# Pooled attention and mixer on one core: K and Q laid out by the host, scores by matmuls on 64 rows

## The chip, the cores and the metric

The kernel runs on one core of a Trainium2 chip. The metric is the device time of one execution in microseconds (us). TensorE is PE in the profile (PEld is its weight load), VectorE is DVE, ScalarE is ACT, GpSimd is POOL, and SyncE (SP) issues the transfers.

## The reference

```python
# q, k, v: (4, 8, 1152, 64) float32
q_pool = q.reshape(B, H, 576, 2, 64).mean(axis=3)
scores = 64 ** -0.5 * q_pool @ k.transpose(0, 1, 3, 2)      # (B, H, 576, 1152)
attn = exp(scores - max(scores)); attn = attn / (sum(attn) + 1e-9)
x = (attn @ v).transpose(0, 2, 1, 3).reshape(B, 576, 512)
u = x + (x^T @ U @ V)^T                                     # U: (576, 32), V: (32, 576)
out = u + max(u @ w_ch1, 0) @ w_ch2                         # 512 -> 2048 -> 512
```

## The kernel before

There are two blocks of code. The first, "attention", works through 16 pairs of heads (A and B, 576 pooled queries each). The 1152 queries of a pair are nine tiles t = 0 to 8 of 128; tile 4 (`MIX`) holds 64 queries of A and 64 of B. The second block, the mixer, is not touched.

All matrix products use float32 values cut in two, a rounded part (hi) and the rest (lo), in the type fp32r. K is kept with its hi part on partitions 0 to 63 and its lo part on 64 to 127 (`kT`); Q stands twice, once on each half, as hi and as lo tensor (`qT`). So one product over 128 rows with `qT_hi` and one with `qT_lo` give all four cross products. For each tile, `scores` makes two such products for each of three key groups of 384 (`C3`), four in tile 4, into three PSUM banks (`ps_scores`, one buffer).

Each step of a pair's loop, called iteration t here, is written out by hand on each engine, which runs its own instructions in that order and waits on semaphores:

- PE: `scores` of tile t+1; three transposes of the probabilities of tile t-1 (`turn_probs`, group 2); three of tile t (group 0); half a window of the product with V (`values`, nine matmuls of 288 columns; none in iteration 4); three transposes that turn K or Q of the next pair (`prep`); three of tile t (group 1). In iteration 4 `turn_out` and in iteration 5 `turn_last` turn the previous pair's output (kept as hi sum over lo sum in `oT`) by nine float32 products with a doubled identity.
- DVE: the maximum of each score bank of tile t+1 (`row_max`) and of the three results; then three subtractions that give the lo part of the turned probabilities (`cut_probs`); the output times the inverse sums in `normalise` (iteration 4) and `normalise_last` (iteration 5).
- ACT: the hi parts of the turned probabilities, three a tile, with a copy of a `prep` bank between them; the exponentials of tile t+1 in two instructions (768 and 384 columns, `softmax`); a copy of a finished window in every other iteration (`copy_out`).
- POOL: hi and lo of the next K and V, the sum of the even and odd queries (`q_twice`), hi and lo of the turned Q.

`scores` of tile t+1 waits for the exponentials of tile t (`probs_head`, then `probs_ready`), since they read the bank that it writes.

Of the kernel before, what the change touches and what calls it, by code (L numbers as in the profile page):

```python
# [9 lines left out]
AX_X = mybir.AxisListType.X  # L10

# [4 lines left out]
def pooled_attention_mixer(  # L16
# [19 lines left out]
    B, H, S, D = q.shape  # L36
    SQ = S // 2
# [14 lines left out]
    RR = 2 * R  # L52
    assert 2 * RR == P
# [4 lines left out]
    QCOLS = (NQT + 1) * P  # L58

    def qcol(t):  # L60
        return t * P if t <= MIX else (t + 1) * P

    qf = q.rearrange("b h (s two) d -> (b h) s (two d)", two=2)
    kf = k.rearrange("b h (p t) d -> (b h) p t d", p=P)
    vf = v.rearrange("b h (p t) d -> (b h) p t d", p=P)

    with ExitStack() as whole:
# [5 lines left out]
        ident_twice = whole.enter_context(nc.sbuf_tensor("ident_twice", [P, D], F32))  # L73
# [5 lines left out]
        trio = [whole.enter_context(nc.psum_tensor(f"trio{n}", [P, 3, BANK], F32)) for n in range(2)]  # L79
        solo = [whole.enter_context(nc.psum_tensor(f"solo{n}", [P, BANK], F32)) for n in range(2)]  # L80
# [17 lines left out]
        with ExitStack() as ctx:  # L98
            def sb(name, shape, dt=F32):
                return ctx.enter_context(nc.sbuf_tensor(name, shape, dt))  # L100

            k_raw = [sb(f"k_raw{x}", [P, NKT, D]) for x in "AB"]
            v_raw = [sb(f"v_raw{x}", [P, NKT, D]) for x in "AB"]
            q_raw = sb("q_raw", [P, NQT, 2, D])
            k_parts = [sb(f"k_parts{x}", [P, NKT, 2, D], F32R) for x in "AB"]
            q_twice = sb("q_twice", [P, NQT, 2, D])
            kT = [sb(f"kT{x}", [P, S], F32R) for x in "AB"]
            qT = [sb(f"qT_{x}", [P, QCOLS], F32R) for x in ("hi", "lo")]
            qT_whole = sb("qT_whole", [P, C3])
# [3 lines left out]
            oT = sb("oT", [P, 2 * SQ])  # L113
            v_ab_raw = sb("v_ab_raw", [P, 2 * SQ])
            ones = sb("ones", [P, 1])
            part_max = sb("part_max", [P, NQT, 3])
# [4 lines left out]
            ps_scores, ps_probs = trio  # L121
            ps_out, ps_prep = solo
# [4 lines left out]
            zeros_set, ident_set = sem("zeros_set"), sem("ident_set")  # L127
            pool_step = sem("pool_step")
            k_cut_hi, v_cut_hi = sem("k_cut_hi"), sem("v_cut_hi")
            v_cut = [sem(f"v_cut{x}") for x in "AB"]  # L130
            k_cut = [sem(f"k_cut{x}") for x in "AB"]
            q_added = sem("q_added")
            prep_turned = sem("prep_turned")
            prep_done = sem("prep_done")

            q_hi, q_cut = sem("q_hi"), sem("q_cut")
# [7 lines left out]
            out_full, out_copied = sem("out_full"), sem("out_copied")  # L144
            x_turned, x_last = sem("x_turned"), sem("x_last")
            x_head, x_ready = sem("x_head"), sem("x_ready")
            first_hi = sem("first_hi")
# [6 lines left out]
            PREP = {3: ("A", 0), 4: ("A", 1), 5: ("q", 0), 6: ("A", 2), 7: ("q", 1), 8: ("B", 0),  # L154
                    0: ("B", 1), 1: ("B", 2), 2: ("q", 2)}
            BEFORE = -1
            AHEAD = 3
# [5 lines left out]
            def preps(i, t):  # L163

                return NQT * i + t + NQT - AHEAD

            SCORED = AHEAD + 4

            def prep_bank(i, t):

                if i is BEFORE and t < SCORED:
                    return [ps_probs[:, 0, :], ps_probs[:, 1, :], ps_probs[:, 2, :], ps_prep[:, :]][t - AHEAD]
                return ps_out[:, :] if i is BEFORE and t == SCORED else ps_prep[:, :]

            def q_source(bank, g):
                return bank[:, 0:C3] if g != 1 else bank[:, 0:C3].rearrange("p (a n) -> p a n", a=2)

            def q_halves(qt, g):

                if g == 0:  # L180
                    return qt[:, 0:C3]
                if g == 2:
                    return qt[:, qcol(6):qcol(6) + C3]
                gap = QCOLS - 2 * SQ
                mid = qt[:, C3:C3 + 2 * (C3 // 2 + gap)].rearrange("p (a n) -> p a n", a=2)
                return mid[:, :, 0:C3 // 2]

# [10 lines left out]
            def _(sp):  # L198
                def load_k(x, j):
                    sp.dma_start(k_raw[x][:, :, :], kf[bass.ds(j + PAIRS * x, 1)].rearrange("o p t d -> (o p) t d")  # L200
                                 ).then_inc(k_in[x], 16)

                def load_v(x, j):
                    sp.dma_start(v_raw[x][:, :, :], vf[bass.ds(j + PAIRS * x, 1)].rearrange("o p t d -> (o p) t d")
                                 ).then_inc(v_in[x], 16)

                def load_q(j):
                    a = qf[bass.ds(j, 1)].rearrange("o s e -> (o s) e")
                    b = qf[bass.ds(j + PAIRS, 1)].rearrange("o s e -> (o s) e")
                    raw = q_raw[:, :, :, :].rearrange("p t two d -> p t (two d)")  # L210
                    sp.dma_start(raw[:, 0:MIX, :], a[0:MIX * P, :].rearrange("(t p) e -> p t e", p=P)).then_inc(q_in, 16)
                    sp.dma_start(raw[0:HALF, MIX, :], a[MIX * P:SQ, :]).then_inc(q_in, 16)
                    sp.dma_start(raw[HALF:P, MIX, :], b[0:P - HALF, :]).then_inc(q_in, 16)
                    sp.dma_start(raw[:, MIX + 1:NQT, :],
                                 b[P - HALF:SQ, :].rearrange("(t p) e -> p t e", p=P)).then_inc(q_in, 16)
# [7 lines left out]
                def pair(i, first, last):  # L223
                    if last:
                        return
# [111 lines left out]
            def _(pe):  # L337
# [138 lines left out]
                for t in range(5, NQT):  # L476
                    mix_low(pe, 0, t)
# [501 lines left out]
```

## Time and profile before

| | |
|---|---|
| time, median of 3 runs | 1002.37 us (1001.62 to 1002.51) |
| profiled execution, span from first to last instruction | 999.7 us |
| its own time: span and what lies around it | some 2.7 us over the span, by the median |
| attention, about 10 to 554 us | PE busy 538.3 of 544.0 us |
| one steady pair of heads | 33.91 us |
| mixer, 569 to 1000 us | PE busy 426.7 of 431.0 us |

The times of this trace are read from the starts of instructions: a matmul's shown duration holds its passage through the array, which the next one overlaps, so the distance of two starts is what one costs in a stream. The granted clock of TensorE is 1.00 (of 2.4 GHz) from 10 us to the end.

### The profile page before, as it was taken

How to read it: one execution, taken by the hardware profiler on the slowest of the kernel's cores; microseconds unless marked ns; L12 is line 12 of the kernel's file. 1: busy time of each engine (PE TensorE's matmuls, PEld its weight loads, DVE VectorE, ACT ScalarE, POOL GpSimd, SP SyncE). 2: the span in 40 equal slices, each digit the busy share in tenths (PEclk: the TensorE clock that was granted, in tenths of full speed). 3: DMA queues.
4: the chain of work that ended last, by engine and by line, in shares of the span. 5: the costliest groups of instructions: out<-in, count | busy, mean ns of one | idle time of the engine just before them, and what ended most of it. 6: DMA issues, size and time to landing. Idle time of an engine off the chain costs nothing. (4 is left out here: it accounts for less than half of the span.)

```text
span 999.7 us, 18983 instructions
## 1 busy us (share of the span) xinstructions
PE 983.5 (98%) x6288; PEld 923.5 (92%) x6288; DVE 563.8 (56%) x1308; ACT 544.0 (54%) x1355; POOL 330.6 (33%) x263
## 2 busy tenths in 40 slices
PE   5999999999999999999999999999999999999998
PEld 4899999999999999999999679999899999999997
DVE  5888888888888888888888362122121221221211
ACT  5888888888888888888888244111111111111110
POOL 4555455545655464646353085100000000000000
PEclk9999999999999999999999999999999999999999
DMA  4120212021202111121110180000000100100000
GB/s 130 49 72 25 71 47 71 24 71 47 71 24 71 47 58 36 57 61 41 54 35 1 56 282 1 1 32 1 1 33 1 31 0 0 31 0 0 32 1 32
DMA packets 40347, 42.39 MB, mean 42 GB/s; under 512 B 5120, under 2 KB 27648, under 8 KB 40320
## 3 DMA queue, kind: packets, MB, share of 16 engines
q1 hardware_dynamic: 40320, 42.02, 13.7%
q8 instruction: 18, 0.29, 0.1%
q14 instruction: 9, 0.07, 0.0%
HBM read 37.29 MB, written 4.72 MB: 42 GB/s over the span
## 5 line engine op out<-in xcount | busy, mean ns | idle before, releaser
L566 DVE TENSOR_REDUCE part_max<-trio 128x1 f32<-128x384 f32 x432 | 217.3, 552 | 79.8 <-PE trio L379 72.9
L511 ACT ACTIVATE pT_hi<-trio 128x384 fp32r<-128x384 f32 x432 | 197.9, 493 | 76.7 <-PE trio L392 75.6
L577 DVE TENSOR_TENSOR pT_lo<-trio,pT_hi 128x384 fp32r<-128x384 f32 x432 | 214.3, 549 | 1.2 <-ACT pT_hi L511 1.2
L857 ACT ACTIVATE hT<-trio 128x384 fp32r<-128x384 f32 x96 | 47.3, 492 | 306.2 <-PE trio L759 306.2
L505 ACT ACTIVATE probs<-trio,neg_max 128x768 f32<-128x768 f32 (+1 forms) x288 | 211.3, 744 | 3.0 <-DVE neg_max L571 3.0
L913 DVE SCALAR_TENSOR_TENSOR hT<-trio,hT 128x384 fp32r<-128x384 f32 x96 | 53.5, 558 | 274.4 <-ACT hT L857 274.4
L392 PE MATMUL trio<-ident,probs 128*128 128x128 f32 x1296 | 188.4, 272 | 2.3 <-DVE pT_lo L577 2.3
L770 PE MATMUL trio<-w_hi,hT 128*128 128x512 f32 x576 | 179.1, 392 | 0.0
L392 PEld LDWEIGHTS trio<-ident,probs 128*128 128x128 f32 x1296 | 154.2, 140 | 8.6 <-issue 3.3
L759 PE MATMUL trio<-uT_hi,w_hi 128*128 128x384 f32 x384 | 131.1, 342 | 0.0
L759 PE MATMUL trio<-uT_lo,w_hi 128*128 128x384 f32 x384 | 129.4, 337 | 0.0
L759 PE MATMUL trio<-uT_hi,w_lo 128*128 128x384 f32 x384 | 128.8, 335 | 0.0
L770 PEld LDWEIGHTS trio<-w_hi,hT 128*128 128x128 f32 x576 | 106.8, 188 | 18.1
L770 PE MATMUL trio<-w_lo,hT 128*128 128x512 f32 x288 | 113.9, 395 | 0.0
L379 PE MATMUL trio<-kTA,qT_hi 128*128 128x384 f32 x240 | 88.5, 369 | 3.1 <-ACT probs L505 2.3
L379 PE MATMUL trio<-kTB,qT_hi 128*128 128x384 f32 x240 | 86.4, 360 | 0.4 <-ACT probs L505 0.3
L304 POOL TENSOR_TENSOR qT_hi<-qT_whole,ones 128x384 fp32r<-128x384 f32 x46 | 38.1, 829 | 147.1 <-ACT qT_whole L497 147.1
L379 PE MATMUL trio<-kTA,qT_lo 128*128 128x384 f32 x240 | 81.5, 339 | 0.0
L409 PE MATMUL solo<-pT_hi,v_partsB 128*128 128x288 f32 x288 | 81.4, 305 | 0.0
L409 PE MATMUL solo<-pT_hi,v_partsA 128*128 128x288 f32 x288 | 81.0, 304 | 0.0
L409 PE MATMUL solo<-pT_lo,v_partsA 128*128 128x288 f32 x288 | 81.0, 304 | 0.0
L379 PE MATMUL trio<-kTB,qT_lo 128*128 128x384 f32 x240 | 81.0, 337 | 0.0
(93 smaller groups left out, 1607.2 us busy)
## 6 DMA issues: line engine op xcount, KB each, us to landing
q_raw<-in_q_dram SPq DMA_DIRECT2D x32, 256.0 KB, 3.3
w_raw<-in_moe_w_ch_dram SPq DMA_DIRECT2D x16, 512.0 KB, 9.9
k_rawA<-in_k_dram SPq DMA_DIRECT2D x16, 288.0 KB, 3.5
k_rawB<-in_k_dram SPq DMA_DIRECT2D x16, 288.0 KB, 3.1
v_rawA<-in_v_dram SPq DMA_DIRECT2D x16, 288.0 KB, 2.8
v_rawB<-in_v_dram SPq DMA_DIRECT2D x16, 288.0 KB, 2.9
out_dram<-X SPq DMA_DIRECT2D x16, 256.0 KB, 2.1
q_raw<-in_q_dram SPq DMA_DIRECT2D x32, 32.0 KB, 3.0
```

The costliest lines, as they stand in the source:

```text
L304: nc.gpsimd.tensor_tensor(hi, whole_g, one.broadcast_to(list(hi.shape)), ALU.mult).then_inc(q_hi, 1)
L379: mm = pe.matmul(ps_scores[:, c, 0:C3], qT[part][:, col:col + P], kT[x][:, c * C3:(c + 1) * C3], start=(n == 0), stop=(n == 2 * len(parts) ...
L392: mm = pe.transpose(ps_probs[:, c, n * P:(n + 1) * P], probs[t % 3][:, kt * P:(kt + 1) * P], ident[:, :])
L409: mm = pe.matmul(ps_out[:, 0:WIN], v_parts[x][:, kt, :], pT[part][:, kt, w * WIN:(w + 1) * WIN], start=(kt == 0 and part == 0), stop=(kt = ...
L505: nc.scalar.activation(probs[t % 3][:, lo * C3:hi * C3].rearrange("p (c n) -> p c n", n=C3), ps_scores[:, lo:hi, 0:C3], ACT.Exp, bias=neg_ ...
L511: nc.scalar.activation(pT[0][:, 3 * c:3 * c + 3, t * P:(t + 1) * P], ps_probs[:, c, 0:C3].rearrange("p (n m) -> p n m", n=3), ACT.Copy).th ...
L566: nc.vector.tensor_reduce(part_max[:, t, c:c + 1], ps_scores[:, c, 0:C3], AX_X, ALU.max).then_inc(max_part, 1)
L577: nc.vector.tensor_tensor(pT[1][at], ps_probs[:, c, 0:C3].rearrange("p (n m) -> p n m", n=3), pT[0][at].bitcast(F32), ALU.subtract).then_i ...
L759: mm = pe.matmul(ps_h[:, f % 2, 0:C3], w1[a][:, dt, f * P:(f + 1) * P], uT[s][b][:, dt, :], start=(dt == 0 and n == 0), stop=(dt == ND - 1 ...
L770: mm = pe.matmul(ps_acc[:, n, :], hT[:, a, f % 2, n * P:(n + 1) * P], w2[b][:, f, :], start=(f == 0 and e == 0), stop=(f == NF - 1 and e = ...
L857: nc.scalar.activation(hT[:, 0, f % 2, :], ps_h[:, f % 2, 0:C3], ACT.Relu).then_inc(h_hi, 1)
L913: nc.vector.scalar_tensor_tensor(out=hT[:, 1, f % 2, :], in0=ps_h[:, f % 2, 0:C3], scalar=0.0, in1=hT[:, 0, f % 2, :].bitcast(F32), op0=AL ...
```

## The change

The host passes Q as (head, 64, even/odd, 576), K as (head, two key halves x 64, 576) and V as its tile stands in memory. Nothing of K and Q is turned on the chip any more. K now has the first 576 keys on partitions 0 to 63 and the others on 64 to 127, as a hi and a lo tensor; Q is loaded on both halves. A product over 64 rows serves one half of the keys, and three products (hi hi, lo hi, hi lo) take the place of four; the two halves write different banks.

```diff
+            k_raw = [sb(f"k_raw{x}", [P, SQ]) for x in "AB"]
...
+            kT = [[sb(f"kT{x}_{n}", [P, SQ], F32R) for n in ("hi", "lo")] for x in "AB"]
...
+            o_hi, o_lo = sb("o_hi", [P, OCOLS]), sb("o_lo", [P, OCOLS])
...
-            ps_scores, ps_probs = trio
-            ps_out, ps_prep = solo
+            ps_scores, ps_probs, ps_out = quad[0], quad[1][:, 0:3, :], quad[1][:, 3, :]
+            ps_x = ps_probs[:, 2, :]
@@ tensor: scores @@
-                    for c in range(3):
-                        if c == 2 and not first:
+                    for c in range(2):
+                        if c == 1 and not first:
                             pe.wait_ge(probs_ready, tiles(i, t))
...
-                            for part in range(2):
-                                mm = pe.matmul(ps_scores[:, c, 0:C3], qT[part][:, col:col + P],
-                                               kT[x][:, c * C3:(c + 1) * C3],
...
+                            for a, b in TERMS:
+                                for half in range(2):
+                                    at = slice(half * D, (half + 1) * D)
+                                    mm = pe.matmul(ps_scores[:, 2 * c + half, 0:WIN], qT[b][at, col:col + P],
+                                                   kT[x][a][at, c * WIN:(c + 1) * WIN],
@@ tensor: turn_probs, turn_out, turn_last, pair @@
+                    if c == 2 and t == 4 and not first:
+                        pe.wait_ge(x_head, i)
+                    if c == 2 and t == 5 and not first:
+                        pe.wait_ge(x_ready, i)
...
+                def turn_out(i, done):
+
+                    pe.wait_ge(o_added, i + 1)
+                    pe.wait_ge(pT_lo, done)
+                    for n in range(3):
+                        mm = pe.transpose(ps_x[:, n * P:(n + 1) * P], o_hi[:, (n + 1) * P:(n + 2) * P], ident[:, :])
...
+                def turn_last(i, done):
+
+                    pe.wait_ge(x_head, i + 1)
+                    pe.wait_ge(pT_lo, done)
+                    for n, at in enumerate((XB - 1, 0)):
+                        mm = pe.transpose(ps_x[:, n * P:(n + 1) * P], o_hi[:, at * P:(at + 1) * P], ident[:, :])
...
-                            prep(i, t)
...
+                        if t == 4 and not first:
+                            turn_out(i - 1, 3 * tiles(i, t))
+                        if t == 5 and not first:
+                            turn_last(i - 1, 3 * tiles(i, t))
@@ scalar: softmax, copy_out, pair @@
-                    for n, (lo, hi, done) in enumerate([(0, 2, probs_head), (2, 3, probs_ready)]):
...
+                    for n, done in enumerate([probs_head, probs_ready]):
...
+                                             ps_scores[:, 2 * n:2 * n + 2, 0:WIN], ACT.Exp, bias=neg_max[:, t:t + 1],
...
+                    nc.scalar.activation(o_hi[x * D:(x + 1) * D, o_span(x, w)], ps_out[0:D, 0:WIN], ACT.Copy)
+                    nc.scalar.activation(o_lo[x * D:(x + 1) * D, o_span(x, w)], ps_out[D:P, 0:WIN],
                                          ACT.Copy).then_inc(out_copied, 1)
...
-                            if t <= AHEAD or not last:
-                                prep(*before)
@@ vector: row_max, normalise, normalise_last @@
+                    for c in range(2):
+                        dve.wait_ge(scores_full, 2 * tiles(i, t) + c + 1)
+                        nc.vector.tensor_reduce(part_max[:, t, c:c + 1], ps_scores[:, 2 * c:2 * c + 2, 0:WIN], AX_XY,
...
+                    scaled(i, (0, P), 1, 3, 0, 0)
+                    scaled(i, (0, P), MIX + 1, 3, 0, 1).then_inc(x_head, 1)
...
+                    scaled(i, (0, HALF), MIX, 1, 0, 0)
+                    scaled(i, (0, P), NQT - 1, 1, 0, 1)
+                    scaled(i, (HALF, P), MIX, 1, 1, 1)
+                    scaled(i, (0, P), 0, 1, 1, 0).then_inc(x_ready, 1)
@@ gpsimd: rounded, add_out @@
+                def rounded(out, in_, scale=1.0):
+
+                    return nc.gpsimd.tensor_scalar(out, in_, scale, 1.0, ALU.mult, ALU.mult)
...
+                def add_out(j):
+
+                    pool.wait_ge(out_copied, 4 * j + 4)
+                    nc.gpsimd.tensor_tensor(o_hi[:, :], o_hi[:, :], o_lo[:, :], ALU.add).then_inc(o_added, 1)
```

`scaled` multiplies one piece of the turned output by the inverse sums (one `tensor_tensor`). The order on TensorE, around the start of the scores of tile 7 (end of iteration 5). Before, the rows are half a window's last matmul, the turn of Q, a transpose group and the scores:

```order
L409 MATMUL solo<-pT_hi,v_partsA 128x288
L352 MATMUL solo<-ident,q_twice 128x128 x3
L389 REGISTER_ALU
L392 MATMUL trio<-ident,probs 128x128 x3
L379 MATMUL trio<-kTB,qT_hi 128x384
L379 MATMUL trio<-kTB,qT_lo 128x384
```

With the change (`quad` is all of PSUM, `o_hi` the output before it is turned):

```order
L357 MATMUL quad<-pT_hi,v_partsA 128x288
L335 REGISTER_ALU
L342 MATMUL quad<-ident,probs 128x128 x3
L376 MATMUL quad<-ident,o_hi 128x128 x2
L312 REGISTER_ALU
L325 MATMUL quad<-kTB_hi,qT_hi 128x288 x2
L325 MATMUL quad<-kTB_lo,qT_hi 128x288 x2
L325 MATMUL quad<-kTB_hi,qT_lo 128x288 x2
```

The turn of Q is gone, two transposes of the output stand before the scores, and a key group has six matmuls (each row is a pair, one on each half of the partitions), for two groups.

On GpSimd, from the rounding of a pair's V of head A to the Q of the next pair's head A. Before:

```order
L289 TENSOR_TENSOR v_partsA<-v_rawA,v_partsA 128x9x64
L277 TENSOR_TENSOR k_partsA<-k_rawA,ones 128x9x64
L280 TENSOR_TENSOR k_partsA<-k_rawA,k_partsA 128x9x64
L271 TENSOR_TENSOR q_twice<-q_raw 128x1152
L304 TENSOR_TENSOR qT_hi<-qT_whole,ones 128x384
L306 TENSOR_TENSOR qT_lo<-qT_whole,qT_hi 128x384
```

With the change:

```order
L256 TENSOR_TENSOR v_partsA<-v_rawA,v_partsA 128x9x64
L262 TENSOR_TENSOR o_hi<-o_hi,o_lo 128x640
L221 TENSOR_SCALAR kTA_hi<-k_rawA 128x576
L233 TENSOR_TENSOR kTA_lo<-k_rawA,kTA_hi 128x576
L241 TENSOR_TENSOR q_sum<-q_raw 128x576
L221 TENSOR_SCALAR q_sum<-q_sum 128x576
L221 TENSOR_SCALAR qT_hi<-q_sum 128x576
L248 TENSOR_TENSOR qT_lo<-q_sum,qT_hi 128x576
```

The sum of the output's two parts now stands between V and K, and Q takes four instructions a head.

## Rows read from the trace of the kernel before

**Rows 1.** The page, busy time of an engine, its share, its instructions.

```profile
PE 983.5 (98%) x6288; PEld 923.5 (92%) x6288; DVE 563.8 (56%) x1308; ACT 544.0 (54%) x1355; POOL 330.6 (33%) x263
```

**Rows 2.** Windows, one pair: us, busy PE, PEld, DVE, ACT, POOL, clock, DMA, GB/s.

```profile
300.07:333.98 33.91, 33.91 (x262) 33.58 (x260) 28.71 (x71) 29.17 (x77) 18.32 (x17) 1.00 0.18 52
```

**Rows 3.** Timeline of PE, iteration 6: start us, duration us, line, output<-inputs.

```profile
307.95 0.42 PE L379 MATMUL trio<-kTB,qT_hi 128*128 128x384 f32 x1
308.21 0.33 PE L379 MATMUL trio<-kTB,qT_lo 128*128 128x384 f32 x1
...
309.10 0.81 PE L392 MATMUL trio<-ident,probs 128*128 128x128 f32 x6
309.67 0.38 PE L409 MATMUL solo<-pT_lo,v_partsA 128*128 128x288 f32 x1
309.89 0.30 PE L409 MATMUL solo<-pT_hi,v_partsA 128*128 128x288 f32 x1
...
310.94 0.49 PE L352 MATMUL solo<-ident,k_partsA 128*128 128x128 f32 x3
311.27 0.49 PE L392 MATMUL trio<-ident,probs 128*128 128x128 f32 x3
311.52 0.42 PE L379 MATMUL trio<-kTB,qT_hi 128*128 128x384 f32 x1
```

**Rows 4.** Timeline of all engines, first pair, where PE has no `values` yet.

```profile
14.53 0.44 PE L379 MATMUL trio<-kTA,qT_hi 128*128 128x384 f32 x1 [1.23 <-ACT probs L505]
14.81 0.34 PE L379 MATMUL trio<-kTA,qT_lo 128*128 128x384 f32 x1
...
15.19 1.49 DVE L566 TENSOR_REDUCE part_max<-trio 128x1 f32<-128x384 f32 x3 [1.74 <-PE trio L379]
...
16.90 0.90 ACT L505 ACTIVATE probs<-trio,neg_max 128x768 f32<-128x768 f32 x1 [0.20 <-DVE neg_max L571]
17.70 0.19 ACT L505 ACTIVATION_READ_ACCUMULATOR probs<-trio,neg_max 128x1 f32 x1
17.79 0.57 ACT L505 ACTIVATE probs<-trio,neg_max 128x384 f32<-128x384 f32 x1
17.94 0.44 PE L379 MATMUL trio<-kTA,qT_hi 128*128 128x384 f32 x1 [1.11 <-ACT probs L505]
```

**Rows 5.** Timeline of PE, starts of iterations 3, 4 and 5; iteration 4 again.

```profile
295.45 0.42 PE L379 MATMUL trio<-kTA,qT_hi 128*128 128x384 f32 x1
...
300.07 0.42 PE L379 MATMUL trio<-kTB,qT_hi 128*128 128x384 f32 x1
...
304.18 0.42 PE L379 MATMUL trio<-kTB,qT_hi 128*128 128x384 f32 x1
...
333.98 0.42 PE L379 MATMUL trio<-kTB,qT_hi 128*128 128x384 f32 x1
```

**Rows 6.** Timeline of weight loads, two that had nothing to wait for.

```profile
549.76 0.19 PEld L409 LDWEIGHTS solo<-pT_hi,v_partsA 128*128 128x128 f32 x1
549.87 0.19 PEld L409 LDWEIGHTS solo<-pT_lo,v_partsA 128*128 128x128 f32 x1
```

**Rows 7.** Groups by line and shape: busy us, mean ns of one, idle before.

```profile
L577 DVE TENSOR_TENSOR pT_lo<-trio,pT_hi 128x384 fp32r<-128x384 f32 x432 | 214.3, 549 | 1.2 <-ACT pT_hi L511 1.2
L271 POOL TENSOR_TENSOR q_twice<-q_raw 128x1152 f32<-128x1152 f32 x15 | 40.0, 2666 | 87.2 <-PE solo L352 87.2
L280 POOL TENSOR_TENSOR k_partsB<-k_rawB,k_partsB 128x576 fp32r<-128x576 f32 x16 | 22.8, 1423 | 1.3
L277 POOL TENSOR_TENSOR k_partsB<-k_rawB,ones 128x576 fp32r<-128x576 f32 x16 | 18.9, 1181 | 4.8 <-DMA k_rawB<-in_k_dram 4.8
L517 ACT ACTIVATE oT<-solo 128x288 f32<-128x288 f32 x64 | 26.8, 419 | 7.7 <-PE solo L409 7.7
```

**Rows 8.** Timeline of the start: the sum of the queries, the first scores.

```profile
6.26 1.36 DVE L634 TENSOR_TENSOR q_twice<-q_raw 128x1152 f32<-128x1152 f32 x1 [0.91 <-DMA q_raw<-in_q_dram]
...
10.40 0.66 PE L379 MATMUL trio<-kTA,qT_hi 128*128 128x384 f32 x1 [0.55 <-ACT kTA L486]
```

More of the change, by code:

```diff
@@ L10 @@
 AX_X = mybir.AxisListType.X
+AX_XY = mybir.AxisListType.XY
 P = 128
@@ L26, in pooled_attention_mixer @@
 ):
-    B, H, S, D = q.shape
-    SQ = S // 2
+    BH, D, _, SQ = q.shape
+    S = 2 * SQ
+    B = out.shape[0]
+    H = BH // B
     PAIRS = B * H // 2
@@ L207, in load_q @@
[L207 to L215, printed above, removed]
+                    sp.dma_start(v_raw[x][:, :, :], v[j + PAIRS * x]).then_inc(v_in[x], 16)
@@ L320, in pair @@
                     cut_values(1, i)
-                    if not last:
-                        cut_keys(1, i + 1)
-                        cut_queries(i, 5)
-                        cut_queries(i, 7)
-                each_pair(pool, pair)
+                for i in range(PAIRS):
+                    pair(i, i == 0, i == PAIRS - 1)
                 pool.wait_ge(uv_in, 192)
-                nc.gpsimd.tensor_tensor(v_ab[:, :], v_ab_raw[:, :], ones[:, :].broadcast_to([P, 2 * SQ]),
-                                        ALU.mult).then_inc(v_ab_hi, 1)
+                rounded(v_ab[:, :], v_ab_raw[:, :]).then_inc(v_ab_hi, 1)
                 pool.wait_ge(v_ab_hi, 1)
@@ L402, in values @@
                         pe.wait_ge(pT_lo, 3 * (tiles(i, last_tile) + 1))
-                        if w == 0 and not first:
-                            pe.wait_ge(x_head, i)
                         if not (first and w == 0):
@@ L446, in pair @@
                         turn_probs(i, t, 0, first)
-                        if t == 4 and not first:
-                            turn_out(i - 1)
-                        if t == 5 and not first:
-                            turn_last(preps(i, AHEAD if last else 5))
                         if t < 4 and not first:
@@ L598, in between_max @@
                     if t == 7:
+                        if not first:
+                            dve.wait_ge(x_ready, i)
                         invert(i, 0)
@@ L649, in pair @@
                             cut_probs(*before, 1)
-                            if t == 5 and not first:
-                                normalise_last(i - 1)
                             cut_probs(*before, 2)
@@ L655, in pair @@
                             normalise(i - 1)
+                        if t == 5 and not first:
+                            normalise_last(i - 1)
                 each_pair(dve, pair)
```

335 lines of the change are left out of this document (128 added, 207 removed).

## The prediction

> **What bounds the kernel now.** The page first: PE is busy for 98% of the span, and no other engine for more than 56% [rows 1]. The windows say where: in one steady pair of heads PE is busy for all of its 33.91 us, DVE for 28.71, ACT for 29.17, POOL for 18.32, at the full granted clock [rows 2]. The timeline of PE then takes an iteration apart by the starts: 3.57 us, of which the scores take 1.15, six transposes 0.57, nine products with V 1.27, the three transposes that turn K 0.33 and three more 0.25 [rows 3]. In a stream a score product costs (309.10 - 308.21) / 5 = 0.178 us, the first one of a group 0.08 more; a product of 288 columns (310.94 - 309.89) / 8 = 0.131; a transpose 0.11.
>
> There is a second bound close behind. In the first pair PE has no products with V yet, and its scores wait 1.11 us for ACT [rows 4]. That stretch shows the loop from scores to scores, which no engine can shorten by being idle: 0.66 us from the first score product to the first maximum, 1.49 for three maxima, 0.22 to the exponential, 1.04 from there to the next scores, 3.41 in all. So a steady iteration is bound by PE (3.57), and once PE has lost 0.16 us it is bound by this loop.
>
> **What the change does to PE.** The turns of K and Q go: three transposes an iteration, 0.33. The scores become twelve half-height products of 288 columns instead of six full ones of 384. No row shows a half-height product, so its price is bounded from both sides. If two on different halves of the array run side by side, a pair of them costs what one of 288 columns costs, 0.131: 6 x 0.131 + 0.08 = 0.87 for a tile, 0.28 less than now. If they follow each other, 12 x 0.131 + 0.08 = 1.65, 0.50 more. Between these stands a third price, by the weights: two loads with nothing to wait for start 0.11 us apart [rows 6], and twelve of them are 1.32. I take side by side, because the two products share neither rows, nor inputs, nor a PSUM bank; both other prices stay as rivals. An iteration on PE is then 3.57 - 0.33 - 0.28 = 2.96.
>
> The Trainium skill, "TensorEngine Tiling (Array Packing)", Key Properties, says that tiles work independently and can load weights and multiply in parallel; by that the price is the one taken. The Trainium skill, "TensorE: Matmul & The Clock Gate", LDWEIGHTS, says that a load's time goes by its columns and not by its rows; by that alone, with loads one behind the other, it is the price by the weights.
>
> **What it does to the loop.** Three maxima over 384 columns become two over 576. By the start distances within 1.49 (an instruction of 384 shows 0.55, [rows 7]) one costs 0.47; two of 576 are 1.49 if all goes by columns, and some 1.41 if a part of 0.08 is fixed: I take 1.45. The first exponential shrinks from 768 to 576 columns; 768 and 384 take 0.90 and 0.57 [rows 4], so 192 columns are 0.165. The first key group has three pairs instead of two products: the third starts at 0.28 - 0.05 + 0.13 = 0.36, and its maximum 0.34 later (0.38 now, [rows 4], with 96 columns fewer): 0.72 with a little for the step, against 0.66. The loop: 3.41 - 0.04 - 0.165 + 0.06 = 3.27. That exceeds PE's 2.96, so the loop binds. The second key group now waits for the second exponential some 0.7 us after the first, which PE bears from its slack of 0.3. I take 3.30.
>
> **The other engines.** ACT loses nine copies of 384 columns a pair (none under the 0.42 of a 288-column one, [rows 7]) and gains four of 288: 29.17 - 3.8 + 1.7 = 27.1. DVE gains four pieces of at most 192 columns, each under the 0.55 of a 384-column one: at most 28.71 + 2.2 = 30.9, more likely 29.5. POOL, per pair: K and V 4 x (1.18 + 1.42) = 10.4; Q per head half of 2.67, two roundings and a subtraction, 1.33 + 2 x 1.18 + 1.42 = 5.1; the sum of the output, 640 columns, 1.58 [rows 7]; together 22.2. Its rounding is a new form; between half and 1.2 times the 1.18 of the product with ones I take 1.18, and nothing hangs on it below 2.3. The loads of Q are doubled in bytes, but DMA is at a share of 0.18 [rows 2], and each is asked for half a pair or more ahead. So none of these binds, if each is in time.
>
> **The output's way.** It is the place where new waits lie: the turned output uses bank 2 of the probabilities, so `turn_out` waits for DVE's third cut of tile 3 and for POOL's sum, and behind it in PE's order stand the scores of tile 6. Counted from the start of iteration 4: ACT ends its second exponential at 0.7 and two copies at 1.4, POOL its sum at 3.0; DVE ends the maxima and starts its cuts at 2.3, and the second of that iteration (group 2) is through at 3.3. So the transposes run from 3.3 to 3.63, and that is the iteration; it is 4.11 now [rows 5]. In iteration 5 the two pieces of `normalise` push DVE by 0.1, and `turn_last` waits for the same cut, 3.3 + 0.22: 3.55. In iteration 6 four pieces delay the maxima by 0.15: 3.42. Iteration 3, with tile 4's double scores, is 4.62 now; PE then has 4.62 - 0.33 - 2 x 0.28 = 3.73, and I take 3.80.
>
> **The sum.** A pair: 5 x 3.30 + 3.80 + 3.63 + 3.55 + 3.42 = 30.9 us, against 33.91 (300.07 to 333.98, [rows 5]): 3.0 less, 14 times, 42. The first and the last pair have fewer turns to lose; I count 2 for each. At the start the first scores stand at 10.40, behind turns of K and Q; those go, and the sum of the queries (1.36) is halved [rows 8]: 2 less. At the end POOL's sum of 1.6 is laid behind the last products with V; five products of the mixer now run ahead of `turn_out` and cover it (2 us more if they did not). The mixer is not touched. 999.7 - 48 = 951.7 for the span, and 2.7 around it: **954 us**.
>
> **Rivals.**
>
> *Loads one behind the other* (the other sign): a pair of half products costs 0.22. PE: 3.57 - 0.33 - 1.15 + 1.32 + 0.08 = 3.49. Loop: the sixth product starts at 0.72, so 3.41 - 0.2 + 0.40 = 3.60. A pair: 5 x 3.60 + 4.81 + 3.9 + 3.85 + 3.7 = 34.3; 14 x 0.35 and some 1.5 at both ends, less 2 at the start: 1007 us. For it: the shortest distance of free loads is 0.11 [rows 6]. Against: the loads go to different rows. It decides from about 0.21 us a pair of half products, where a pair of heads is back at 33.9; below that the change gains.
>
> *The halves take turns*: 0.262 a pair. PE 3.57 - 0.33 - 1.15 + 1.65 = 3.74, loop 3.41 - 0.2 + 0.48 = 3.69; a pair of heads 5 x 3.74 + 5.31 + 4.05 + 4.05 + 3.8 = 35.9, 2.0 more, and 2 more in all elsewhere: 1032 us. This is the change not doing what it says.
>
> *A drain at each change between half and full height.* At most, PE waits for the array to empty: a product shows 0.33 and starts 0.178 apart [rows 3], so 0.15, twice an iteration. PE is then at 2.96 + 0.30 = 3.26, as long as the loop; the iteration 3.35, and 4.05, 3.8, 3.75 and 3.5 for the four others: 31.85 a pair. 14 x 2.05 + 6 less: 967 us. For it or against it no row speaks: this program never changes height. The Trainium skill, "TensorEngine Tiling (Array Packing)", Key Properties, says that a change of mode drains TensorE; by that it is this case.
>
> *POOL or the output's way binds*: if POOL's rounding took over 2.3 us (8 of them, 30.9 - 22.2 = 8.7 us of room), or iterations 4 to 6 lost 0.5 each: about 980. Rows of POOL speak against the first.
>
> **How the numbers follow.** Side by side without drains 0.40, with drains 0.22, loads in line 0.16, turns 0.13, output or POOL 0.09. The forecast is that of the likeliest, 954; its own range is 946 to 962. The range of 945 to 1010 takes in the drains, POOL and most of the loads in line, and leaves out the turns. About 0.2% (2 us) can be told from no change. Faster: 0.40 + 0.22 + 0.09 less a little, and a small part of the loads in line, 0.72; same 0.04; slower 0.24.
>
> **What would show it.** Score products of two halves that start within a few ns of each other, and pairs 0.13 apart: right; 0.22: loads; each 0.13 apart: turns. PE waiting for `probs` of ACT in most iterations: the loop binds. A gap of some 0.15 between scores and transposes: drains. PE waiting for `o_hi` in iteration 4: POOL's sum is late. The forecast is wrong if a pair of heads is not near 31 us.

## The result, and the profile after

The changed kernel takes 992.92 us (991.22 to 993.97), against 1002.35 in the same comparison: the ratio is 0.9907, 95% interval 0.9895 to 0.9918. It is faster by 9.4 us, where 48 were forecast. The span of the profiled execution is 991.9 us, 7.8 less than before.

The busy line of the page, which answers to [rows 1], and the windows of one steady pair of heads (us, busy PE, PEld, DVE, ACT, POOL, clock, DMA share, GB/s), which answer to [rows 2]:

```profile
PE 955.1 (96%) x6608; PEld 820.9 (83%) x6608; DVE 563.3 (57%) x1225; ACT 520.4 (52%) x1276; POOL 329.1 (33%) x294
...
311.01:344.29 33.28, 32.29 (x281) 27.13 (x280) 28.68 (x67) 27.70 (x72) 18.11 (x19) 1.00 0.27 71
```

A pair is 33.28 us where it was 33.91; 30.9 was forecast. No engine became busier. PE is now idle for 0.99 us of a pair, 0.79 of it in iteration 4; elsewhere the time is lost between the starts of its products. The timeline of PE over one iteration (start us, duration us; x2 merges the two halves' products) answers to [rows 3]:

```profile
307.40 0.40 PE L325 MATMUL quad<-kTB_hi,qT_hi 64*128 64x288 f32 x2
307.63 0.29 PE L325 MATMUL quad<-kTB_lo,qT_hi 64*128 64x288 f32 x2
307.76 0.30 PE L325 MATMUL quad<-kTB_hi,qT_lo 64*128 64x288 f32 x2
308.08 0.40 PE L325 MATMUL quad<-kTB_hi,qT_hi 64*128 64x288 f32 x2
...
308.45 0.29 PE L325 MATMUL quad<-kTB_hi,qT_lo 64*128 64x288 f32 x2
308.67 0.88 PE L342 MATMUL quad<-ident,probs 128*128 128x128 f32 x6
309.30 0.38 PE L357 MATMUL quad<-pT_hi,v_partsA 128*128 128x288 f32 x1
...
310.59 0.49 PE L342 MATMUL quad<-ident,probs 128*128 128x128 f32 x3
311.01 0.40 PE L325 MATMUL quad<-kTA_hi,qT_hi 64*128 64x288 f32 x2
...
311.62 0.40 PE L325 MATMUL quad<-kTA_hi,qT_hi 64*128 64x288 f32 x2
```

The reader sees three things. Two half products share a row, and the rows lie 0.13 apart: the halves run side by side, the price that was taken. The second key group does not follow the first: it starts 0.32 after that group's last row instead of 0.13; to the next second group (311.62) it is 3.54. And the last three transposes are followed by scores only 0.42 later, where it was 0.25. The weight loads say what the second group waits for (the bracket: idle time before, and what ended it); they answer to [rows 6]:

```profile
308.08 0.19 PEld L325 LDWEIGHTS quad<-kTB_hi,qT_hi 64*128 64x128 f32 x2 [0.26 <-ACT probs L426]
308.19 0.19 PEld L325 LDWEIGHTS quad<-kTB_lo,qT_hi 64*128 64x128 f32 x2
...
308.67 0.64 PEld L342 LDWEIGHTS quad<-ident,probs 128*128 128x128 f32 x6 [0.16 <-issue]
```

The timeline of ACT over the same stretch shows what stands ahead of the exponential that it waits for:

```profile
307.21 0.73 ACT L426 ACTIVATE probs<-quad,neg_max 128x576 f32<-128x576 f32 x1
307.83 0.20 ACT L426 ACTIVATION_READ_ACCUMULATOR probs<-quad,neg_max 128x1 f32 x1
...
308.76 1.37 ACT L432 ACTIVATE pT_hi<-quad 128x384 fp32r<-128x384 f32 x3
310.01 0.75 ACT L426 ACTIVATE probs<-quad,neg_max 128x576 f32<-128x576 f32 x1
310.64 0.21 ACT L426 ACTIVATION_READ_ACCUMULATOR probs<-quad,neg_max 128x1 f32 x1
310.73 0.75 ACT L426 ACTIVATE probs<-quad,neg_max 128x576 f32<-128x576 f32 x1
311.35 0.22 ACT L426 ACTIVATION_READ_ACCUMULATOR probs<-quad,neg_max 128x1 f32 x1
```

So there is a loop that the prediction did not count. It runs from the second score group to the transposes (0.59 us), through six transposes (0.63), on until ACT has copied the last of them (the third `pT_hi`, 0.71), and, behind it in ACT's order, through both exponentials with their accumulators to the next second group (1.61): 3.54 us. The starts of iterations 3, 4 and 5 and of the score group that ends the pair, on PE, answer to [rows 5] (the two rows of DVE belong to iteration 4):

```profile
325.17 0.40 PE L325 MATMUL quad<-kTA_hi,qT_hi 64*128 64x288 f32 x2
...
329.30 0.40 PE L325 MATMUL quad<-kTB_hi,qT_hi 64*128 64x288 f32 x2
...
330.00 1.42 DVE L482 TENSOR_REDUCE part_max<-quad 128x1 f32<-128x576 f32 x2 [0.55 <-PE quad L325]
...
331.55 1.49 DVE L493 TENSOR_TENSOR pT_lo<-quad,pT_hi 128x384 fp32r<-128x384 f32 x3
...
332.17 0.55 PE L342 MATMUL quad<-ident,probs 128*128 128x128 f32 x3 [0.79 <-DVE pT_lo L493]
332.72 0.52 PE L368 MATMUL quad<-ident,o_hi 128*128 128x128 f32 x3
333.17 0.40 PE L325 MATMUL quad<-kTB_hi,qT_hi 64*128 64x288 f32 x2
...
344.27 0.40 PE L325 MATMUL quad<-kTA_hi,qT_hi 64*128 64x288 f32 x2
```

Measured in this way over a steady pair (forecast in brackets): iterations 7, 8, 0, 1, 2, called plain below, take 3.61, 3.55, 3.52, 3.54, 3.56 (3.30 each), iteration 3 4.13 (3.80), 4 3.87 (3.63), 5 3.89 (3.55), 6 3.60 (3.42). Before it was 3.57 for the plain ones and 4.62, 4.11, 3.77 for 3, 4 and 5. The first pair's loop, which answers to [rows 4], and the start, which answers to [rows 8]:

```profile
7.01 0.76 DVE L557 TENSOR_TENSOR q_sum<-q_raw 128x576 f32<-128x576 f32 x1 [1.91 <-DMA q_raw<-in_q_dram]
...
8.38 1.40 POOL L233 TENSOR_TENSOR kTB_lo<-k_rawB,kTB_hi 128x576 fp32r<-128x576 f32 x1
8.52 1.87 DVE L559 SCALAR_TENSOR_TENSOR qT_lo<-q_sum,qT_hi 128x576 fp32r<-128x576 f32 x1 [0.75 <-ACT qT_hi L447]
...
10.54 0.61 PE L325 MATMUL quad<-kTA_hi,qT_hi 64*128 64x288 f32 x2 [10.54 <-DVE qT_lo L559]
10.92 0.47 PE L325 MATMUL quad<-kTA_lo,qT_hi 64*128 64x288 f32 x2
...
14.32 0.61 PE L325 MATMUL quad<-kTA_hi,qT_hi 64*128 64x288 f32 x2 [1.97 <-ACT probs L426]
...
18.26 0.61 PE L325 MATMUL quad<-kTA_hi,qT_hi 64*128 64x288 f32 x2 [0.66 <-ACT probs L426]
```

The first scores stand at 10.54 instead of the forecast 8.4. The first iterations are 3.78 and 3.94; the pairs of half products start 0.24 apart there, and 0.131 from about 22 us on. The groups that answer to [rows 7]:

```profile
L493 DVE TENSOR_TENSOR pT_lo<-quad,pT_hi 128x384 fp32r<-128x384 f32 x432 | 214.2, 551 | 2.2 <-ACT pT_hi L432 2.1
L262 POOL TENSOR_TENSOR o_hi<-o_hi,o_lo 128x640 f32<-128x640 f32 x16 | 24.6, 1537 | 216.1 <-ACT o_lo L443 216.1
L221 POOL TENSOR_SCALAR qT_hi<-q_sum 128x576 fp32r<-128x576 f32 x31 | 20.9, 673 | 2.6
```

### The profile page after: what moved, and what is told of

Read it like the earlier page. It is cut to its first block and busy times, and to the rows that moved or that the text cites. A ratio compares the mean times of both kernels' runs of the same rounds, so it can differ in the third digit from the quotient of the medians.

```text
span 991.9 us, 19139 instructions
## 1 busy us (share of the span) xinstructions
PE 955.1 (96%) x6608; PEld 820.9 (83%) x6608; DVE 563.3 (57%) x1225; ACT 520.4 (52%) x1276; POOL 329.1 (33%) x294
## 5 line engine op out<-in xcount | busy, mean ns | idle before, releaser
L482 DVE TENSOR_REDUCE part_max<-quad 128x1 f32<-128x576 f32 x288 | 206.6, 753 | 66.0 <-PE quad L325 65.3
L432 ACT ACTIVATE pT_hi<-quad 128x384 fp32r<-128x384 f32 x432 | 194.6, 493 | 89.1 <-PE quad L342 87.1
L493 DVE TENSOR_TENSOR pT_lo<-quad,pT_hi 128x384 fp32r<-128x384 f32 x432 | 214.2, 551 | 2.2 <-ACT pT_hi L432 2.1
L342 PE MATMUL quad<-ident,probs 128*128 128x128 f32 x1296 | 199.4, 281 | 16.6 <-DVE pT_lo L493 14.3
L426 ACT ACTIVATE probs<-quad,neg_max 128x576 f32<-128x576 f32 x288 | 211.4, 748 | 6.6 <-DVE neg_max L487 4.9
L342 PEld LDWEIGHTS quad<-ident,probs 128*128 128x128 f32 x1296 | 144.1, 141 | 49.7 <-issue 31.4
L694 PE MATMUL quad<-w_hi,hT 128*128 128x512 f32 x576 | 179.1, 392 | 0.0
L683 PE MATMUL quad<-uT_hi,w_hi 128*128 128x384 f32 x384 | 131.1, 341 | 0.0
L683 PE MATMUL quad<-uT_lo,w_hi 128*128 128x384 f32 x384 | 129.5, 337 | 0.0
L683 PE MATMUL quad<-uT_hi,w_lo 128*128 128x384 f32 x384 | 128.9, 336 | 0.0
L325 PE MATMUL quad<-kTA_hi,qT_hi 64*128 64x288 f32 x320 | 63.3, 391 | 13.9 <-DVE qT_lo L559 10.5
```

The lines of the kernel that those rows point to most:

```text
L325: mm = pe.matmul(ps_scores[:, 2 * c + half, 0:WIN], qT[b][at, col:col + P], kT[x][a][at, c * WIN:(c + 1) * WIN], start=(n == 0), stop=(n = ...
L342: mm = pe.transpose(ps_probs[:, c, n * P:(n + 1) * P], probs[t % 3][:, kt * P:(kt + 1) * P], ident[:, :])
L426: nc.scalar.activation(probs[t % 3][:, n * SQ:(n + 1) * SQ].rearrange("p (c n) -> p c n", n=WIN), ps_scores[:, 2 * n:2 * n + 2, 0:WIN], AC ...
L432: nc.scalar.activation(pT[0][:, 3 * c:3 * c + 3, t * P:(t + 1) * P], ps_probs[:, c, 0:C3].rearrange("p (n m) -> p n m", n=3), ACT.Copy).th ...
L482: nc.vector.tensor_reduce(part_max[:, t, c:c + 1], ps_scores[:, 2 * c:2 * c + 2, 0:WIN], AX_XY, ALU.max).then_inc(max_part, 1)
L493: nc.vector.tensor_tensor(pT[1][at], ps_probs[:, c, 0:C3].rearrange("p (n m) -> p n m", n=3), pT[0][at].bitcast(F32), ALU.subtract).then_i ...
```

## The experiments

Theory A, read from this trace: the plain iterations are set by the loop through ACT's two exponentials and its copy. Rivals: PE's own work with drains at the changes of height, or DVE's maxima. Each time is a median, with its ratio to the kernel before on the same chip.

**a_full.** One product of full height per pair, the two banks in turn; part of the score sums is left out. No height changes are left.

```diff
-                                for half in range(2):
-                                    at = slice(half * D, (half + 1) * D)
-                                    mm = pe.matmul(ps_scores[:, 2 * c + half, 0:WIN], qT[b][at, col:col + P],
+                                mm = pe.matmul(ps_scores[:, 2 * c + n % 2, 0:WIN], qT[b][:, col:col + P],
```

> Every pair of half-height score products becomes one full-height product of 288 columns, written to the pair's two banks by turns: the same number of steps on TensorE at 0.131 us, but no change of height. It leaves out part of the score sums (each bank gets one or two of its three products). If the changes of height cost what the trace of the changed kernel suggests (transposes that are 0.42 instead of 0.28 us ahead of the scores, 0.09 and 0.06 behind them, 0.1 at each group's first pair), an iteration falls from 3.55 to about 3.35, bound by the loop of hand-offs, and the time to 965 to 970 us. If the hand-offs from engine to engine bind and the changes of height lie beside them, it stays at 3.5, 985 to 993 us.

981.41 us, 0.9796 (0.978 to 0.9812), between the two ranges expected. Plain iterations take 3.39 to 3.47, but for iteration 2, which stays at 3.56; iteration 3 falls to 3.87, 6 rises to 3.74, and a pair is 32.5. The second group still waits for ACT's exponential, 0.29 in the iteration at 308 us, but the stretch that the loop shares with PE is shorter: 0.50 from the second group to the transposes instead of 0.59, 0.57 for six transposes instead of 0.63. The height changes are worth some 11 us, and they act within the loop.

**b_max.** The maxima are taken over 144 of each 288 columns.

```diff
-    ps_scores[:, 2 * c:2 * c + 2, 0:WIN], AX_XY
+    ps_scores[:, 2 * c:2 * c + 2, 0:WIN // 2], AX_XY
```

> VectorE takes the maximum over 144 instead of 288 columns of each bank (part of the row is left out of the maximum), 0.3 us less for each of two maxima. If the loop scores, maxima, exponential, scores binds, an iteration falls by 0.2 or more: under 965 us. If TensorE with its changes of height binds, or the loop that goes past VectorE (second score group, transposes, ScalarE's hi part, both exponentials, second score group), nothing moves: 988 to 994 us.

985.97 us, 0.9838 (0.9822 to 0.9854), just under the range in which nothing moves. The plain iterations stay at 3.52 to 3.57 (7 falls by 0.05) and iteration 3 at 4.13; iterations 4, 5 and 6 fall to 3.57, 3.73 and 3.49. So DVE's maxima bear on iterations 4 to 6, and hardly on any other.

**c_values.** The lo part of the probabilities is left out of the product with V, nine of 18 products a window.

```diff
-products = [(kt, part) for kt in range(NKT) for part in range(2)]
+products = [(kt, 0) for kt in range(NKT)]
```

> The product with V leaves out the lo part of the probabilities: 9 matmuls a window instead of 18, 0.5 to 0.65 us less on TensorE in eight of nine iterations. If TensorE binds, an iteration falls until the loops take over, 3.35 to 3.4: 968 to 975 us. If the loop over ScalarE binds at 3.54, as its terms add up in the trace (0.59 second group, 0.63 and 0.27 transposes, 0.41 hi part, 0.72 and 0.92 exponentials), it stays within 8 us of 993.

991.37 us, 0.9892 (0.9876 to 0.9909). PE loses 0.5 us or more in eight of nine iterations, and a pair gets 0.09 shorter in all: the plain ones take 3.52 to 3.57 (7 falls by 0.09), iteration 3 falls by 0.11 to 4.02, and 4 grows by 0.07 to 3.94. PE's own work does not set the plain iterations.

**e_between.** The transposes of the third probability group stand between the two score groups: two more changes of height, the same work.

```diff
+                        if c == 1 and between is not None:
+                            between()          # turn_probs(*before, 2, first)
                         if c == 1 and not first:
```

> The three transposes of group 2 of the tile before stand between the two score groups, where TensorE waits for the second exponential, instead of behind them: nothing is left out. It adds two changes of height to an iteration. If a change costs 0.15 to 0.25 us on TensorE, an iteration grows by 0.1 to 0.3: 1005 to 1035 us. If changes are nearly free and the loop over ScalarE binds, it loses three transposes: 3.3, about 960 us.

1052.87 us, 1.0488 (1.045 to 1.0526), over both ranges expected. Plain iterations take 3.75 to 3.81. A pair grows by 3.4 us, 1.1 of it in these; iterations 3 to 6 hold the rest (4.55, 4.29, 4.62, 4.33), and no run tells why those grow more. PE's timeline prices the changes:

```profile
308.51 0.29 PE L327 MATMUL quad<-kTA_hi,qT_lo 64*128 64x288 f32 x2
308.74 0.55 PE L344 MATMUL quad<-ident,probs 128*128 128x128 f32 x3
309.21 0.40 PE L327 MATMUL quad<-kTA_hi,qT_hi 64*128 64x288 f32 x2
309.45 0.29 PE L327 MATMUL quad<-kTA_lo,qT_hi 64*128 64x288 f32 x2
```

From the last row of one score group to the second of the next are 0.94 us. Without a change of height, [rows 3] has for the same steps 0.13 from a product to the transposes, 0.25 for three of them and 0.22 for the first product of a group: 0.60. The two changes together cost 0.34.

**g_exp.** The second exponential covers one bank; its last 288 probabilities are zero, so a quarter of the keys is left out. Only ACT has less to do.

```diff
-                                             ps_scores[:, 2 * n:2 * n + 2, 0:WIN], ACT.Exp
+                                             ps_scores[:, 2 * n:2 + n, 0:WIN], ACT.Exp
```

> The second exponential takes one bank (288 columns) instead of two and the last 288 probabilities of a row are zeros set once: it leaves out a quarter of the keys, only on ScalarE, 0.25 us a tile; TensorE and VectorE do the same as before. If the loop over ScalarE binds (second score group, six transposes, the third hi part, both exponentials), plain iterations fall from 3.55 until the next loop (first score group, maxima, first exponential) takes over at about 3.45: 977 to 983 us, and not much under, since that loop does not hold the second exponential. If something on TensorE bound, nothing would move: 990 to 994.

992.28 us, 0.9913 (0.9891 to 0.9935): the total did not move, as if the theory had fallen. But the plain iterations fell from some 3.55 to between 3.34 and 3.42, and in ten pairs iteration 6 rose from 3.60 to 4.76. DVE and POOL there:

```profile
304.21 1.41 DVE L502 SCALAR_TENSOR_TENSOR row_sum<-row_sum 128x3 f32<-128x3 f32 x1
305.55 0.14 DVE L489 TENSOR_REDUCE neg_max<-part_max 128x1 f32<-128x2 f32 x1
```

```profile
304.19 1.42 POOL L256 TENSOR_TENSOR v_partsB<-v_rawB,v_partsB 128x576 fp32r<-128x576 f32 x1
```

DVE's addition of two row sums (`add_sums`, three columns, usually 0.15) starts 0.02 after a POOL operation and ends with it; the negated maximum and the next exponential stand behind it. Ten such sums are 12.5 us over their usual time.

**d_old.** The other half of the change: the host's layout and the output's transposes stay, the scores are those of before (one product of full height over K's two parts, three groups of 384, K loaded twice, so that POOL's cut of K has twice the columns).

```diff
-                                    mm = pe.matmul(ps_scores[:, 2 * c + half, 0:WIN], qT[b][at, col:col + P],
-                                                   kT[x][a][at, c * WIN:(c + 1) * WIN],
+                                mm = pe.matmul(ps_scores[:, c, 0:C3], qT[part][:, col:col + P],
+                                               kT[x][:, c * C3:(c + 1) * C3],
```

> The host's layout and the output's five transposes stay, and the scores are those of the kernel before: six full-height products of 384 columns a tile, with K's hi on one half of the partitions and lo on the other, three banks, exponentials over 768 and 384 columns, three maxima. Nothing is left out. If the changes of height and the even split of the exponentials are what the half-height scores lose (they lengthen the loop over ScalarE by 0.15 and by 0.25 for the wider second group), an iteration is 3.42 to 3.45, set by the loop of the first pair of the kernel before, and the time 970 to 980 us, faster than with the half-height scores. If the half-height scores gain on balance, this is slower: over 993 us, TensorE taking 0.28 us a tile more.

1032.89 us, 1.0309 (1.0295 to 1.0323). By its expectation the half-height scores would gain 40 us on balance. But here 29 of the 48 sums are long, 31.9 us over their usual time, each ending with a POOL operation. b_max has 29 long sums as well, of 0.45 to 0.59, all in iterations 6 and 8; its plain iterations 7, 0, 1 and 2 have none, and what it shows of them stands.

**f_start** and **h_old_start.** In the changed kernel, and in d_old, POOL's first cut of K waits until Q is cut, and 36 transposes run before the first scores.

```diff
+                for n in range(WARM):
+                    pe.transpose(ps_x[:, (n % 3) * P:(n % 3 + 1) * P], ident[:, :], ident[:, :])
...
-                    cut_keys(1, i)
                     if first:
                         pool.wait_ge(q_cut[0], 1)
+                    cut_keys(1, i)
```

> The changed kernel, with GpSimd's first cut of K waiting until VectorE has cut the first queries, and 36 transposes of the identity on TensorE before the first scores. If the first pair loses time because VectorE's cut of the queries (1.87 us) collides with GpSimd and because TensorE's products are 0.24 us apart after its idle start instead of 0.131, the first pair and the start lose 2 to 4 us: 989 to 991. If not, 993.

> The scores of the kernel before on the host's layout, with the edits at the start as in the run with 36 transposes: the sum of both, 2 to 4 us under the run without them, if each does what its own run shows.

993.10 us, 0.9919 (0.9905 to 0.9932), and 1032.42 us, 1.0309 (1.0295 to 1.0323). With f_start the cut of Q on DVE takes 0.76 instead of 1.87, the first scores stand at 9.11 with products 0.13 to 0.2 apart, and the first pair is 32.70 instead of 34.26. The profiled span is 989.7, 2.2 less, but the times do not tell it from no change. The scores from 12.41 on, after 2.2 us without work for PE, are 0.24 apart again, those from 16.35 on 0.13, and between them the granted clock is low (windows, columns as above):

```profile
12.00:14.00 2.00, 1.59 (x12) 1.46 (x12) 0.46 (x1) 1.07 (x4) 1.36 (x1) 0.55 0.90 328
14.00:16.00 2.00, 1.68 (x8) 1.14 (x6) 1.57 (x4) 0.92 (x2) 1.75 (x4) 0.60 0.37 114
```

h_old_start was expected 2 to 4 us under d_old and is 0.5 under it.

**i_exp_sums** and **j_old_sums.** g_exp and d_old, with the row sums added by a reduction over one SBUF operand. The added 1e-9 is left out.

```diff
-nc.vector.scalar_tensor_tensor(out=row_sum[:, 0, s], in0=row_sum[:, 0, s], scalar=1e-9,
-                               in1=row_sum[:, 1, s], op0=ALU.add, op1=ALU.add)
+nc.vector.tensor_reduce(sum_all[:, s], row_sum[:, :, s].rearrange("p n t -> p t n"), AX_X, ALU.add)
```

> As the run with the short second exponential (its last 288 probabilities are zero, so a quarter of the keys is left out), and VectorE adds the two row sums by a reduction over one SBUF operand in place of an operation with two (the 1e-9 is dropped). Theory A (the loop through ScalarE sets the plain iterations, and the gain of the short exponential was lost again where VectorE's sums of three columns stood for some 1.4 us until a GpSimd operation ended): the sums take under 0.25 us everywhere, the iterations of 4.76 go back to 3.4 to 3.6, and the total falls by about the excess of the ten long sums, 12.5 us, to 978 to 982. Rival B (the sums are only where a wait shows that something else sets): total 989 to 994, and another operation takes the wait. Rival C (the reduction is held as long as the sums were, since it reads SBUF too): sums at 1.4 us again, 992.

> As the run with the host's layout and the five output transposes but the scores of before (one product of full height over K's two parts, three groups of 384, K loaded twice), and the row sums added by a reduction over one SBUF operand. Theory A: the 30 us by which that run was slower than before are the 29 long sums (31.9 us over their usual 0.15), so that the total falls to 998 to 1004, the time of before, and the difference to the changed kernel, 5 to 11 us, is what the scores alone are worth. Rival B: the long sums stood beside other waits and the total falls by less than 10 us; then layout and transposes themselves cost some 20 us.

980.79 us, 0.9782 (0.9767 to 0.9796): 11.5 less than g_exp, near the 12.5 of its long sums. 1001.74 us, 0.9998 (0.9988 to 1.0007): 31.2 less than d_old, near its 31.9. The reductions, of i_exp_sums here, take 0.15:

```profile
L503 DVE TENSOR_REDUCE sum_all<-row_sum 128x3 f32<-128x6 f32 x48 | 7.2, 150 | 0.0
```

Rivals B and C of the expectations fall. With the shorter exponential a plain iteration is 3.38 and every pair 32.4. PE then has no gap left, and ACT hardly one, in an iteration with copies (windows, columns as above; behind it the starts on PE):

```profile
307.42:310.81 3.39, 3.39 (x31) 3.00 (x30) 3.06 (x8) 3.34 (x10) 3.12 (x3) 1.00 0.52 143
```

```profile
307.42 0.40 PE L328 MATMUL quad<-kTA_hi,qT_hi 64*128 64x288 f32 x2
...
307.79 0.29 PE L328 MATMUL quad<-kTA_hi,qT_lo 64*128 64x288 f32 x2
307.92 0.33 PE L328 MATMUL quad<-kTA_hi,qT_hi 64*128 64x288 f32 x2
308.09 0.30 PE L328 MATMUL quad<-kTA_lo,qT_hi 64*128 64x288 f32 x2
```

The second group now follows the first at 0.13, where it was 0.32.

The shorter exponential shortens ACT's own work too, which is a rival that no run takes apart from the loop. The iterations without copies do. In the changed kernel ACT is idle for only 0.05 us in iterations 7, 0 and 2, which hold copies of the output; the shortest distances from start to start of its nine instructions there add up to some 3.41. In 8 and 1, without copies, it is idle for 0.85, and they take 3.55 and 3.54 all the same; with the shorter exponential they fall to 3.36 and 3.35 like the others. So the loop sets them, with ACT's own work some 0.13 behind it in the iterations with copies.

**k_early** and **l_early_start.** An attempt to cut the loop with all work in place: the transposes of the third group ahead of the scores, sums by the reduction; then the same with the start of f_start.

```diff
+                        if t > 0 or not first:
+                            before = (i, t - 1) if t > 0 else (i - 1, NQT - 1)
+                            turn_probs(*before, 2, first)
                         if t < NQT - 1:
                             scores(i, t + 1)
...
-                            turn_probs(*before, 2, first)
                         turn_probs(i, t, 0, first)
```

> The changed kernel with the third key group's transposes of the tile before issued ahead of the score groups, not behind them (no more changes of height than now), and the sums by a reduction. Theory A (the loop second score group, six transposes, third copy of the high part, two exponentials sets the plain iterations at 3.54): three transposes of 0.11 leave it, so it falls to about 3.2, and the next loop or ScalarE's own work of 3.4 to 3.5 in the iterations that copy outputs binds: plain iterations 3.40 to 3.48, total 982 to 988. Rival B (PE's own work and its drains bind): iterations stay at 3.55, total 991 to 994. Rival C (the transposes ahead hold the first score group up, since PE reaches it late already): 3.6 to 3.8, total 1000 to 1015.

> The run before this one with the start of the earlier run: GpSimd's first cut of K waits until Q is cut, and 36 transposes run ahead of the first scores. Theory A: 1 to 2 us under the run before this one, 980 to 987. Rival (the start's gain is lost again before the end): the same time as that run.

1081.47 us, 1.0785 (1.077 to 1.0801), and 1078.02 us, 1.076 (1.0746 to 1.0773), the first far over every range expected. It is nearest to rival C, but dearer than its price: plain iterations take 3.87 to 3.97, iterations 4 and 5 5.4 and up to 6.4. The waits of k_early (total us, times, longest) name it; in the changed kernel PE waits for DVE's cuts 14 us and DVE for the scores 65:

```profile
DVE part_max L483 <- PE quad L326: 145.6, 144, 2.1
...
PEld quad L343 <- DVE pT_lo L494: 60.6, 119, 1.6
```

The bank that these transposes write is free only after DVE's cut of the tile before, and that stands behind the maxima; now the scores stand behind it too.

## Why the prediction was wrong

The sign and the price of the half products were right, the size was wrong by a factor of five. The step that failed is this one: "The second key group now waits for the second exponential some 0.7 us after the first, which PE bears from its slack of 0.3. I take 3.30." The wait is there, and PE has the time. But the wait does not end in PE's slack: the second group is followed by the transposes whose copy stands ahead of the exponentials on ACT. It closes a loop of 3.54, longer than the counted one of 3.27. That the loop sets the plain iterations is shown: less work for PE (c_values) or DVE (b_max) leaves them at 3.55, and a shorter second exponential takes them to 3.38 and the total to 980.8, once the long sums are away. A second step failed beside it: the forecast put the changes of height at nothing. They lengthen PE's own iteration and the stretch of the loop that lies on PE, and cost 11 us (a_full).

Point by point:

- **Half products side by side at 0.131.** Right. The two of a pair start 3 to 4 ns apart, their loads too, and the pairs are 0.131 apart. Loads in line and halves in turn, the two rivals that end slower or later, are out. The price was right in the stream: [rows 3] had it at 0.131 for a full-height product. The Trainium skill, "TensorEngine Tiling (Array Packing)", Key Properties, says that tiles work independently; the trace agrees.
- **PE's iteration of 2.96.** Mis-sized: with the loop shortened it is 3.35 to 3.40. The starts show where: 0.42 for three transposes and a change instead of 0.25, 0.24 for the first pair instead of 0.21, 0.17 for the first pair of the second group instead of 0.13 (308.09 in i_exp_sums), 0.22 from the last scores to the transposes instead of 0.13, six transposes in 0.63 instead of 0.57. Together they are 0.39. That is the drain rival, 0.34 for two changes in e_between, where its bound was 0.30; it lacked the loop too, and its 967 us are 26 short of the time. The Trainium skill, "TensorEngine Tiling (Array Packing)", Key Properties, says that a change of mode drains TensorE; the trace agrees and prices it. Without changes of height (a_full) the gain is 21 us instead of 9.
- **Iterations 3 to 6.** 0.33, 0.24, 0.34 and 0.18 over the forecast. Iteration 3 is PE's chain with these changes: its twelve pairs, transposes, products with V and again transposes follow each other without a wait, 4.13; with less work for PE another limit stands at 4.02 (c_values). In 4 to 6 shorter maxima free 0.30, 0.16 and 0.11 (b_max): these are bound by DVE, as the prediction's account of the output's way had it. In iteration 4 even DVE's times are those forecast: its cuts start 2.25 after the scores, and the second is through at 3.28 (2.3 and 3.3 were forecast). The miss lies behind it: 0.15 from there to `turn_out`, and 0.45 for its three transposes and the change of height, where 0.33 was counted.
- **The other engines.** ACT and DVE were forecast at 27.1 and 29.5 a pair and have 27.7 and 28.7; POOL 22.2 and has 18.1, since its rounding takes 0.67 and not 1.18. None binds by its busy time. `turn_out` does not wait for POOL's sum, which ends at 332.31, but for DVE's second cut, which ends at 332.57.
- **The ends.** First pair 34.26 and last 29.38 (31.4 and 27.5 forecast), first scores 10.54 (8.4): 6.8 us together. At the start the sum of the queries waits for Q until 7.01, where it started at 6.26 before ([rows 8]), and DVE's cut of Q, the layout's last step, took 1.87. Without that collision and with products 0.13 apart for the first scores, f_start has 9.11 and 32.70.
- **The sum.** Plain iterations 1.28 a pair and 3 to 6 1.09, 14 times: 33.2; with 6.8 at the ends 40.0. 951.7 + 40.0 = 991.7; the span is 991.9.

What the parts are worth is shown as well. Layout and output transposes with the scores of before, long sums away (j_old_sums): no change, 0.9998. Three transposes of 0.11 leave PE in every iteration, and a plain iteration goes from 3.57 to 3.50 only (2 stays at 3.56). The half-height scores then bring the 9 us, and nothing of it in the plain iterations (3.50 against 3.54): a pair goes from 33.68 to 33.28, with 0.42 gained in iteration 3 (4.55 to 4.13), 0.38 in 6 (3.98 to 3.60), and 0.20 lost in 4 (3.68 to 3.88) and as much in the plain ones together. The 3.50 may be the counted loop of [rows 4], 3.41 there; no run tells this apart.

No version that computes everything beat the changed kernel beyond its interval. Whether the copy of the third transposed group can leave ACT's way without a new wait stays open.

## What to carry to other kernels

Where a step is split and its second half waits for the second half of another engine's step, follow that wait round to itself, through everything that stands in order ahead of it on that engine, before calling it slack: two loops can lie in one schedule, and the longer one sets it. A change that takes work from the busiest engine is worth only the distance to the next loop, here 0.03 to 0.07 us of 3.57. An experiment whose total does not move is read by iterations: g_exp looked like a refutation and held a gain and a loss of the same size.

## What the runs showed of the hardware

- A DVE operation with two SBUF inputs and three columns stood 1.2 to 1.4 us until a POOL operation ended, 29 times in d_old and ten times in g_exp, and a full one of 576 columns 1.87 instead of 0.76 at the start. In four instances of g_exp where both start within 0.01 us, at 271.84 for one, DVE is through in 0.15 and POOL takes 1.45 instead of 1.42. With one SBUF input it never took over 0.154, 29 times during a POOL operation (j_old_sums). The Trainium skill, "SBUF — State Buffer", SBUF: two separate sides, says that the two engines share a port pair which the first holds for its whole instruction; the trace agrees. In the changed kernel 29 of the 48 sums start in the last 0.12 us of a POOL rounding, and none is held up (0.153 on average), by luck of the times: small shifts of the schedule are worth 10 to 30 us here.
- Two changes between half and full height cost 0.34 us together (e_between): 0.17 more from three transposes to the next scores, 0.02 more for their first pair, 0.09 more from the last scores to the transposes, 0.06 more for the first of these.
- After PE stood idle until 10.5 us, pairs of half products started 0.24 apart until about 22 us, nearly twice the later distance, while the windows from 10 to 22 us give a granted clock of 1.00. With 36 transposes ahead (f_start) they were 0.13 apart by 9.44, and 0.24 apart again from 12.41, after 2.2 us without work; there, until 16, the rows give a granted clock of 0.55 and 0.60, near the lower of the two levels, 1.2 of 2.4 GHz. By the same distance the changed kernel likely ran at that level until about 22 us too; its own rows do not show it.
